# Regrouping slots, logits and scores at the end of a step in a fused attention and soft-MoE kernel

## The edit

On TensorE, `scores` of the next tile no longer stands behind the first hidden product of a step but behind `slots` at the end of the step before (for two tiles ahead). `logits` moves from the same place to the end of the step before, between `slots` and `scores`. `d_transpose` turns all 128 rows of dT in place of 32 and writes 128 columns in place of 32. In the drain, `logits` of the last tile stands ahead of `d_transpose`, and its `add_quadrants` and running maximum move one step up. ScalarE copies `part` ahead of `hidden_reads(0)`; `scl` and `tsum` have two columns, so that VectorE can accumulate one tile while ScalarE prepares the next; for the last tile `scl` is computed after dT.

```diff
--- before.py
+++ after.py
@@ -77,8 +77,8 @@
         rs = sb("rs", [P, 2, HP])
         nm = sb("nm", [P, 2])
         ntm = sb("ntm", [P, 1])
-        scl = sb("scl", [P, 1])
-        tsum = sb("tsum", [P, 1])
+        scl = sb("scl", [P, 2])
+        tsum = sb("tsum", [P, 2])
         dsum = sb("dsum", [P, 1])
 
         w_raw = [x.rearrange("p (k n) -> p k n", n=512)
@@ -441,7 +441,7 @@
                 n = b * T + t
                 pe.wait_ge(dT_done, n + 1)
                 pe.wait_ge(logit_kept, n + 1)
-                transpose(l_bank(n)[:, 2 * P + NS:2 * P + 2 * NS], dT[0:NS, :]).then_inc(dk_psum, 1)
+                transpose(l_bank(n)[:, 2 * P + NS:3 * P + NS], dT[:, :]).then_inc(dk_psum, 1)
 
 
             def slots(b, t):
@@ -482,16 +482,13 @@
                     if known and not 0 <= n + off < N:
                         return None
                     return bb, i % T
-                here, nxt, prev, prev2 = (tile(o) for o in (0, 1, -1, -2))
+                here, nxt, prev, prev2, nxt2 = (tile(o) for o in (0, 1, -1, -2, 2))
                 if here:
                     hidden(*here, 0)
-                if nxt:
-                    scores(*nxt)
                 if second:
                     wp_product(2)
-                if prev2 and not last:
-                    if known and n == 2:
-                        pe.wait_ge(wp_sb, 1)
+                if n == 2:
+                    pe.wait_ge(wp_sb, 1)
                     logits(*prev2)
                 if prev:
                     g_transposes(*prev, 0)
@@ -501,7 +498,7 @@
                     wp_product(3)
                 if prev:
                     g_transposes(*prev, 1)
-                if prev2:
+                if prev2 and not last:
                     add_quadrants(*prev2)
                 if nxt:
                     p_transposes(*nxt)
@@ -513,10 +510,9 @@
                     g_transposes(*prev, 2)
                 if drain:
                     g_transposes(*prev, 3)
+                    logits(*prev)
                 if prev2:
                     d_transpose(*prev2)
-                if drain:
-                    logits(*prev)
                 if here:
                     hidden(*here, 3, range(0, KD // 2))
                 if nxt:
@@ -530,14 +526,21 @@
                     wp_product(1)
                 if second:
                     wp_turns()
+                if drain:
+                    add_quadrants(*prev)
                 if prev2:
                     slots(*prev2)
+                if prev and 2 <= n < N:
+                    logits(*prev)
+                if nxt2:
+                    scores(*nxt2)
 
             pe.wait_ge(const_ready, 16)
             scores(0, 0)
             p_transposes(0, 0)
             attend(0, 0)
             x_transposes(0, 0)
+            scores(0, 1)
             for t in range(T):
                 step(0, t)
             for b in range(1, B - 1):
@@ -717,11 +720,18 @@
 
             def dispatch_exp(b, t):
                 n, p = b * T + t, t % 2
+
+                def scale():
+                    A(scl[:, p:p + 1], nm[:, 1 - p:2 - p], ACT.Exp, scale=-1.0, bias=nm[:, p:p + 1]).then_inc(scl_done, 1)
+
                 act.wait_ge(max_step, 2 * n + 2)
-                need(act, acc_done, n)
-                A(scl[:, :], nm[:, 1 - p:2 - p], ACT.Exp, scale=-1.0, bias=nm[:, p:p + 1]).then_inc(scl_done, 1)
+                need(act, acc_done, n - 1)
+                if n < N - 1:
+                    scale()
                 need(act, dk_psum, n)
-                A(dT[:, :], l_bank(n)[:, P:2 * P], ACT.Exp, bias=nm[:, p:p + 1], accum_out=tsum[:, :]).then_inc(dT_done, 1)
+                A(dT[:, :], l_bank(n)[:, P:2 * P], ACT.Exp, bias=nm[:, p:p + 1], accum_out=tsum[:, p:p + 1]).then_inc(dT_done, 1)
+                if n == N - 1:
+                    scale()
 
 
             def wp_row_copy():
@@ -745,16 +755,20 @@
                         return None
                     return b + i // T, i % T
                 here, nxt, prev, prev2 = (tile(o) for o in (0, 1, -1, -2))
+                if drain:
+                    part_copy(*prev2)
                 if prev:
                     inverse(FC * n - 1, 1)
                     inverse2(FC * n - 1, 1)
                 if known and n == 2:
                     wp_copy()
+                if prev2 and 2 < n < N:
+                    part_copy(*prev2)
                 if here:
                     hidden_reads(*here, 0)
                 if first:
                     w_high(3)
-                if prev2:
+                if prev2 and n in (2, N + 1):
                     part_copy(*prev2)
                 if prev:
                     gT_copy(*prev, 0)
@@ -926,14 +940,15 @@
 
 
             def accumulate(b, t):
-                n = b * T + t
+                n, p = b * T + t, t % 2
                 dve.wait_ge(dT_done, n + 1)
+                dve.wait_ge(scl_done, n + 1)
                 need(dve, sum_step, n)
-                V.scalar_tensor_tensor(out=dsum[:, :], in0=dsum[:, :], scalar=scl[:, 0:1], in1=tsum[:, :],
+                V.scalar_tensor_tensor(out=dsum[:, :], in0=dsum[:, :], scalar=scl[:, p:p + 1], in1=tsum[:, p:p + 1],
                                        op0=ALU.mult, op1=ALU.add).then_inc(sum_step, 1)
                 dve.wait_ge(slot_psum, n + 1)
                 need(dve, acc_done, n)
-                V.scalar_tensor_tensor(out=acc[:, :], in0=acc[:, :], scalar=scl[:, 0:1], in1=sl[:, :],
+                V.scalar_tensor_tensor(out=acc[:, :], in0=acc[:, :], scalar=scl[:, p:p + 1], in1=sl[:, :],
                                        op0=ALU.mult, op1=ALU.add).then_inc(acc_done, 1)
 
 
@@ -959,8 +974,10 @@
                     w_low(3)
                 if here:
                     activation(*here, 0)
-                if prev2:
+                if prev2 and n <= N:
                     running_max(*prev2)
+                if n == N:
+                    accumulate(*tile(-3))
                 if here:
                     cubic(*here, 1)
                 if nxt:
@@ -969,13 +986,15 @@
                     cubic(*here, 2)
                 if prev2:
                     d_copy(*prev2)
+                if n == N:
+                    running_max(*prev)
                 if nxt:
                     x_low(*nxt)
                 if here:
                     activation(*here, 1)
                     cubic(*here, 3)
                     activation(*here, 2)
-                if prev2:
+                if prev2 and n != N - 1:
                     accumulate(*prev2)
```

## The program it belongs to

```python
def attention(q, k, v, mem_k, mem_v):            # [4, 8, 768, 64], 8 memory rows per head
    for c in range(seq // 32):                   # chunks of 32 rows
        ctx = rows [32c - 16, 32c + 40) of k, v  # 16 to the left, 8 to the right
        k_full, v_full = concat(mem, ctx)
        a = softmax(q_c @ k_full.T / 8)
        out_c = a @ v_full
x = attention(...) as [3072, 512]
h = x @ w_in                                     # [3072, 2048]
P = a[0] + a[1]*h + a[2]*h^2 + a[3]*h^3
Q = 1 + |b[0]|*|h| + |b[1]|*h^2
x = (P / (Q + 1e-6)) @ w_out                     # [3072, 512]
logits = x @ phi                                 # [3072, 32], 8 experts of 4 slots
d = softmax(logits, over the 3072 tokens)
slot_input = d.T @ x                             # [32, 512]
slot_out[e] = relu(slot_input[e] @ w1[e]) @ w2[e]
c = softmax(logits, over the 32 slots)
out = c @ slot_out                               # [3072, 512]
```

## The kernel as it stood

| what | value |
|---|---|
| median time, 3 runs | 548.36 us (548.18 lowest, 2702.29 highest) |
| the profiled execution, time / span | 545.95 us / 544.1 us |
| mean granted TensorE clock | 0.982 |
| PE busy | 511.5 us (94%) |
| DVE busy | 444.9 us (82%) |
| ACT busy | 408.6 us (75%) |
| one step in the chain of waits, start of `slots` to start of `slots` | 203.10 to 221.73 us |
| in the stretch 200.00 to 218.63 us: PE, DVE, ACT busy | 18.63, 17.26, 16.13 us |
| 465 to 475 us (the drain): PE busy, granted clock, DMA share | 6.88 us, 0.66, 1.03 |
| 495 to 505 us (the experts): PE busy, granted clock, DMA share | 10.00 us, 1.00, 1.03 |

### One profiled run, no edit

How to read it: one execution, slowest core, us unless ns; L and a number is a source line. 1 busy time by engine, 2 the same in 40 slices (tenths; PEclk the granted TensorE clock), 3 DMA queues, 4 the chain that set the end, 5 groups by cost and what they waited for, 6 DMA issues and landing times.

```text
span 544.1 us, 15702 instructions
## 1 busy us (share of the span) xinstructions
PE 511.5 (94%) x6508; PEld 373.2 (69%) x6508; DVE 444.9 (82%) x824; ACT 408.6 (75%) x775; POOL 0.2 (0%) x4
## 2 busy tenths in 40 slices
PE   2899999999999999999999999999999999679993
PEld 1657777877777777778777777777777777424552
DVE  5797898999899899999988999999899998451243
ACT  1777989888888888898888889888988898511122
POOL 0000000000000000000000000000000000000000
PEclk9999999999999999999999999999999999779997
DMA  8982462113302220321022112202220249989998
GB/s 345 428 328 96 160 252 98 38 64 99 98 19 83 99 92 8 100 98 74 27 100 98 35 66 99 100 5 96 99 91 10 80 156 339 412 331 367 408 412 360
DMA packets 23398, 85.29 MB, mean 157 GB/s; under 512 B 2592, under 2 KB 2720, under 8 KB 21408
## 3 DMA queue, kind: packets, MB, share of 16 engines
q1 hardware_dynamic: 23184, 84.09, 40.8%
q10 hardware_dynamic: 144, 0.20, 0.1%
HBM read 77.99 MB, written 6.29 MB: 155 GB/s over the span
## 4 chain that ended last, share of the span: by engine, by line
PE 89%; DVE 5%; ACT 2%; issue 1%; DMA 1%; DVEq 0%; SPq 0%; ACTq 0%
PE hb L405 17%; PE hb L407 16%; PE hb L406 16%; PE gb L344 9%; PE sl L452 4%; PE at L344 4%; PE mb L429 4%; PE at L382 3%; PE at L358 3%; PE hb L613 1%; PE at L575 1%; PE hb L575 1%; PE sl L561 1%; PE mb L344 1%; PE mb L437 1%
## 5 line engine op out<-in xcount | busy, mean ns | idle before, releaser
L405 PE MATMUL hb<-w_hi,x_hi 128*128 128x512 f32 x384 | 163.0, 424 | 1.5 <-DVE x_lo L886 1.5
L407 PE MATMUL hb<-w_hi,x_lo 128*128 128x512 f32 x384 | 152.1, 396 | 0.0
L406 PE MATMUL hb<-w_lo,x_hi 128*128 128x512 f32 x384 | 151.6, 395 | 0.0
L405 PEld LDWEIGHTS hb<-w_hi,x_hi 128*128 128x128 f32 x384 | 72.7, 189 | 33.0 <-issue 20.3
L407 PEld LDWEIGHTS hb<-w_hi,x_lo 128*128 128x128 f32 x384 | 72.4, 189 | 17.0
L895 DVE SCALAR_TENSOR_TENSOR qq<-h,bm,ab 128x512 f32<-128x512 f32 x96 | 71.8, 748 | 12.5 <-ACT h L694 12.5
L406 PEld LDWEIGHTS hb<-w_lo,x_hi 128*128 128x128 f32 x384 | 73.0, 190 | 12.1
L692 ACT ACTIVATE hs<-hb 128x512 f32<-128x512 f32 x96 | 56.5, 589 | 28.3 <-PE hb L407 28.2
L699 ACT ACTIVATE qq<-qq,cq 128x512 f32<-128x512 f32 x96 | 69.9, 728 | 10.4 <-DVE qq L895 10.3
L900 DVE SCALAR_TENSOR_TENSOR tt<-tt,cst,hs 128x512 f32<-128x512 f32 x96 | 72.1, 751 | 3.4
L910 DVE SCALAR_TENSOR_TENSOR g<-tt,cst,qq 128x512 f32<-128x512 f32 x96 | 71.5, 746 | 2.1
(11 more groups left out here) (152 smaller groups left out, 534.5 us busy)
## 6 DMA issues: line engine op xcount, KB each, us to landing
place<-w SPq DMA_DIRECT2D x60, 512.0 KB, 8.3
v_in<-v_windows SPq DMA_DIRECT2D x24, 520.0 KB, 5.5
kw<-k_windows SPq DMA_DIRECT2D x24, 512.0 KB, 4.6
qT<-q_t SPq DMA_DIRECT2D x24, 256.0 KB, 3.0
wout<-w_out_t SPq DMA_DIRECT2D x4, 1024.0 KB, 21.0
wout<-w_out SPq DMA_DIRECT2D x4, 1024.0 KB, 8.5
g<-w_in SPq DMA_DIRECT2D x3, 1024.0 KB, 9.2
out_dram<-o_c SPq DMA_DIRECT2D x6, 512.0 KB, 5.1
```

The source lines that it names most:

```text
L405: mm(o, x_hi[:, p, xs], w_hi[:, f, kd, :], start=kd == 0, stop=False)
L406: mm(o, x_hi[:, p, xs], w_lo[:, f, kd, :], start=False, stop=False)
L407: i = mm(o, x_lo[:, p, xs], w_hi[:, f, kd, :], start=False, stop=kd == KD - 1)
```

## Forecast, written ahead of the run

TensorE was taken to bound the 24 steps at 18.63 us each. From 548.4 us, 9.3 for the steps and 1.2 for the drain gave 537.9, stated as 538.3 us for small new waits; range 535.5 to 543.0 us.

## Timing with the edit

The edit saved 2.7% of the run time.

| | before | after |
|---|---|---|
| median time | 548.27 us | 532.52 us |
| lowest, highest | 545.93 us, 2702.29 us | 532.32 us, 533.03 us |
| profiled execution, time / span | 545.95 us / 544.1 us | 532.36 us / 530.5 us |
| mean granted clock, profiled execution | 0.982 | 0.994 |
| ratio of the times, 95% interval | | 0.9728 (0.9697 to 0.9759) |

The change makes the kernel 2.7% faster. The highest time of before is one outlying execution, which the ratio leaves out.

The account below looks back on a forecast made before the run.

Parts of the forecast that it names:

- The per-step gain: TensorE's steps: fewer losses at tile-shape changes save 0.41 to 0.46 us a step, 9 to 10 us over some 22 steps.
- one return to full tile shape less: In each step, joining slots, logits and scores removes one return to full shape, saving 0.15 us.
- the transpose (turn) of dT at full shape: In each step, the turn costing 0.17 us plus a 0.20 return becomes 0.11 with no return, saving 0.26 us.
- The regrouping of slots, logits and scores: In each step, joining them saves 0.15 us for one return, perhaps 0.05 us more for entering a shape.
- the step that failed: In the drain, VectorE takes the last tile's maximum before accumulating the tile before; counted 1 to 1.5 us, summed as 1.2.
- The experts' stage should keep its length: Experts' stage: weight loads are released by the same steps and shift with them, so its length stays unchanged.
- The base: The starting time of the sum, 548.4 us, from which the gains of steps and drain were subtracted.
- The way to a slower kernel: In steps, moved-up logits wait for gT's last copy; PE waits 0.6 us, about 551 us; slower by over 2%: 0.02.

## Review

### Why the prediction was wrong

The forecast was 538.3 us with a range of 535.5 to 543.0 us; the kernel took 532.52, against 548.27 before. The main cause of the 15.75 us is the shorter steps: they are 9.2 of the 13.6 us between the two profiled executions, and the new steps with the old drain took 9.9 us off the median. The second cause, whose size the forecast missed, is the drain, the two steps without a hidden product (5.8 us with the new drain and the old steps). Most of what was missed there is TensorE's clock: with the old order kept and TensorE's waits in the drain filled with 32 idle transposes, the kernel already took 543.10 us in place of 548.07.

**The per-step gain: right in sum, two errors inside.** The forecast gave 0.41 to 0.46 us a step, from one return to full tile shape less, 0.15 us, and the transpose (turn) of dT at full shape, 0.26. The turn was right: 0.17 us and 0.43 for the hidden matmul behind it became 0.11 + 0.24. As the only edit it brought the step from 18.62 to 18.37 us, the 21 steps 5.0 us down and the median 6.2. The regrouping of slots, logits and scores was worth 0.28 instead of 0.15 to 0.20: besides the return (0.59 to 0.44 us) logits got shorter, from 1.01 to 0.88 us, now that they follow slots of the same tile shape and not scores of another. So the step is 18.10 us, 0.53 less. Over the 21 steps that would be 11 us, but the trace shows 9.2. Two of the steps are 0.8 to 0.9 us longer than the others: TensorE stood still 0.57 us inside scores and 0.81 us behind scores two steps later, while waiting for nothing that the profile shows. Before, it has no such stop. The new steps with the old drain have them in the same two steps (1.67 us inside scores, 0.27 behind). What they are stays open.

The Trainium skill, in TensorEngine Tiling (Array Packing), section Key Properties, says that a change of the tiling mode drains TensorE. The trace agrees in that work behind a change of shape stands longer: by 0.20 us for a 512-column hidden matmul (0.43 against 0.23), by 0.15 for four transposes (0.59 against 0.44), and by 0.13 for the logits (128x32 tiles) behind scores (64x32 tiles) in place of slots (1.01 against 0.88).

**The drain: the step that failed.** The forecast counted 1.2 us ("So I count 1 to 1.5 us") because VectorE takes the last tile's maximum earlier in the new order; it put the change of TensorE's clock at nothing. The stretch from the last slots of the steps to the first expert product fell from 26.31 to 19.92 us, by 6.4. The forecast looked at the order of the chain alone. That part was about right: with the waits filled and the old order the stretch took 21.74 us, so the order is worth 21.74 - 19.92 = 1.8 us. The other 26.31 - 21.74 = 4.6 us is the clock (with the waits filled, 2.0 us of it was lost again, when the clock fell at the experts instead). The old drain leaves TensorE idle for 1.58, 1.22 and 1.39 us between short pieces of work, the granted clock goes to 0.50, and all behind it runs slow: slots 1.83 against 1.07 us, slot inputs 5.39 against 3.64. The figures lay beside the prediction: a clock of 0.66 from 465 to 475 us, and 1.66 us for slots in the drain that take 0.99 us in a step. They were read as a given, not as something that the change would move. The changed kernel has no wait over 0.87 us there, and in its four executions the mean clock was 0.990 to 0.995, against 0.979 to 0.985 in seven of before.

The Trainium skill, in TensorE: Matmul & The Clock Gate, section What's actually happening, states that the low clock is the default and activity releases it. By that rule filler work should hold the clock, and here it did from 461.5 to 482 us (1.00); behind the filled stretch it fell to 0.50 even so.

What lowers it is not one single wait. With ScalarE's copy ahead of `add_quadrants` (part) back in its old place, the changed kernel waited 1.57 us there, kept its clock at 1.00 and took 533.10 us. Nor do short waits make it safe: the new drain with the old steps fell to 0.50 in its profiled execution behind waits of at most 0.87 us, and the changed kernel with 4 MB fewer weights fell at the first expert product (64 matmuls in 8.77 us in place of 7.07). The runs show that filling TensorE's waits in the drain keeps the clock up there; they do not show which waits count, nor why executions with equal waits differ. So the changed kernel's full clock may in part be the luck of the execution, and its mean of 0.990 to 0.995 does not exclude a short fall: the execution with 4 MB fewer weights had 0.992.

**"The experts' stage should keep its length": wrong by 2.2 us.** The forecast let the loads of weights shift with the steps that release them. They did not follow in full: with the new steps and the old drain TensorE already waited 0.5 us for weights, and the stage took 57.3 us. The drain's further 6.4 us could be followed still less, since DMA already ran at a share of 1.03 there; its pause of before, at 482 to 484 us (139 GB/s), is gone after the change. So TensorE reached two late products 0.88 and 0.72 us ahead of their weights, and experts and combine took 58.47 in place of 56.29 us. These waits are 1.6 of the 2.2 us; the other 0.6 is not traced to a cause. With 4 MB of these weights left out both waits vanished and the last weights landed at 505.16 in place of 515.32 us, but TensorE's clock fell there at the first expert product too, so this run gives no clean size (530.48 us, four executions from 528.88 to 537.20).

**The base.** The sum started from the median, but its durations came from an execution 2.3 us shorter than the median of 548.27. The executions of before spread roughly with their clock: 546.2 and 546.8 us at 0.985, 547.0 and 548.2 at 0.982, 548.1 to 548.7 us at 0.979. After the change the profiled execution and the median agree within 0.2 us. That this spread comes from the falls of the clock is an agreement of numbers and not an experiment. In all, the sum's gain was 10.5 us and 15.75 were measured. The distance of 5.3 us is -0.1 (steps) + 0.2 (start) + 5.2 (drain) - 2.2 (experts) + 2.2 (base).

**The way to a slower kernel** (logits waiting for gT, or VectorE out of slack) did not come: but for 0.39 us on a copy of gT in the last step, no engine made TensorE wait in the steps, though VectorE is now busy for 356.8 of 379.6 us.

### What to carry to other kernels

Where TensorE bounds a stage, look in the chain for matmuls that are longer than their equal neighbours at the same granted clock: in this kernel's steps each marked a change of tile shape, and grouping work of one shape, or doing a small turn at full shape, removed it. In a serial stretch between two dense ones read the granted clock window by window; if it is at half speed, a reordering that shortens TensorE's waits can be worth the clock on the work behind it besides the waits themselves, and a few idle transposes in the waits are a cheap way to test it. Do this for several executions, since here the same drain kept its clock in one and lost it in another. Before the gain of an early stage is carried to the end, look whether the loads of the last stage are released by what got faster, or only run out beside it.

### What the runs showed of the hardware that was not expected

- TensorE's granted clock fell from 1.00 to 0.50 in a stretch with several waits between short work, none of them over 1.58 us in the kernel before and none over 0.87 us in the new drain with the old steps. A wait of 1.57 us in the new order left it at 1.00, and so did waits of up to 0.87 us in the changed kernel.
- In the kernel before, 32 transposes of a constant in these waits were enough to keep it at 1.00 for the stretch, but it fell at 483 us instead, at the start of the expert products (64 matmuls in 8.76 us in place of 7.07).
- The same narrow matmuls cost less behind others of their own tile shape: 32 of logits took 0.88 us behind slots and 1.01 us behind scores.
